# Four buffers for scores made in advance, another queue for their stores, later low halves, earlier high halves

### What does this kernel compute?

```python
# attention: q, k, v are (4, 8, 576, 64)
scores = matmul(q, k^T) / sqrt(64)
kth = 32nd largest score of each row
scores = where(scores >= kth, scores, -1e9)
attn = exp(scores - max); attn = attn / (sum(attn) + 1e-9)
x = matmul(attn, v)                    # laid as (4, 576, 512)
# first MLP, after a Fourier mix
u = x + real(fft over tokens and width of x)
un = (u - mean) / sqrt(var + 1e-6)
x = u + max(un @ w1, 0) @ w2           # 512 -> 2048 -> 512
# second MLP
xn = (x - mean) / sqrt(var + 1e-6) * g
out = x + max(xn @ w1', 0) @ w2'
```

### What was edited?

Scores made in advance get four buffers: the two of before, and two in `un` and `yb`, which are free until the MLP. Their stores are issued by ScalarE, in its own queue, and no longer by the sync engine; TensorE makes them, and ScalarE copies and stores them, one or two slots later in the program. The loads of the first two weight tiles come ahead of the tables. ScalarE makes a weight's high half about a slot earlier. GpSimd's low half of an even weight j waits for the masks of tiles j and j + 1. In the MLP units ScalarE's first high half is made two units in front and the second one unit in front, where both were made one in front.

```diff
@@ -36,6 +36,7 @@
 AHEAD = NT
+ASIDE = 4
 KEPT = TILES - 2 * AHEAD
@@ -246,7 +247,7 @@
         s_ah_ps, s_ah_sb = sem("s_ah_ps"), sem("s_ah_sb")
-        s_ah_st = [sem("s_ah_st0"), sem("s_ah_st1")]
+        s_ah_st = [sem(f"s_ah_st{n}") for n in range(ASIDE)]
         s_ah_in = [sem("s_ah_in0"), sem("s_ah_in1")]
@@ -281,6 +282,17 @@
+        def aside_buffer(e):
+            if e % ASIDE < 2:
+                return aside[:, e % ASIDE, :, :]
+            free = un if e % ASIDE == 2 else yb
+            return free[:, :, :].rearrange("p c d -> p (c d)")[:, 0:2 * S].rearrange("p (a s) -> p a s", a=2)
+        def aside_stored(e):
+            return s_ah_st[e % ASIDE], 16 * (e // ASIDE + 1)
@@ -372,19 +384,15 @@
-            def store_ahead(e):
-                sp.wait_ge(s_ah_sb, e + 1)
-                sp.dma_start(sc_ahead[e], aside[:, e % 2, :, :]).then_inc(s_ah_st[e % 2], 16)
...
             load_ahead(0)
+            for j in range(2):
+                sp.dma_start(wf[:, j, :, :], w_raw[j]).then_inc(s_wraw[j], 16)
             load_ahead(1)
...
             sp.dma_start(alt[:, :], alt_t).then_inc(s_tab, 16)
-            for j in range(2):
-                sp.dma_start(wf[:, j, :, :], w_raw[j]).then_inc(s_wraw[j], 16)
             pair = 2
@@ -395,12 +403,8 @@
                 for m in range(2, SIDE):
-                    if j == (TPP * (m // 2 - 1) + CF + 2 if m % 2 == 0 else TPP * (m // 2) + 1):
+                    if j == (TPP * (m // 2 - 1) + CF + 3 if m % 2 == 0 else TPP * (m // 2) + 2):
                         load_ahead(m)
-                if j >= 1:
-                    store_ahead(j - 1)
-            for e in range(2 * KF - 1, AHEAD):
-                store_ahead(e)
             for r in range(WRING):
@@ -445,6 +449,8 @@
             def weights_low(j):
+                if j % 2 == 0:
+                    pool.wait_ge(s_masked, j + 2)
                 pool.wait_ge(s_whigh, j + 1)
@@ -785,8 +791,8 @@
                     values_back(s)
-                if s < AHEAD:
-                    scores_ahead(s)
+                if 0 < s <= AHEAD:
+                    scores_ahead(s - 1)
                 if s == SEAM:
@@ -815,19 +821,23 @@
                 act.wait_ge(s_ah_ps, e + 1)
-                if e >= 2:
-                    act.wait_ge(s_ah_st[e % 2], 16 * (e // 2))
+                if e >= ASIDE:
+                    act.wait_ge(*aside_stored(e - ASIDE))
                 tails = tile_of((KEPT + 2 * e) % NT)[1] == CF
                 src = Big[:, :, 0:HALF].rearrange("p (a b) n -> p a b n", a=2)
-                dst = aside[:, e % 2, :, :].rearrange("p t (a n) -> p t a n", a=2)
+                dst = aside_buffer(e).rearrange("p t (a n) -> p t a n", a=2)
                 if not tails:
...
+            def store_aside(e):
+                act.wait_ge(s_ah_sb, e + 1)
+                nc.scalar.dma_start(sc_ahead[e], aside_buffer(e)).then_inc(s_ah_st[e % ASIDE], 16)
...
                 e = n - KEPT // 2
-                if e < 2:
-                    act.wait_ge(s_ah_st[e], 16 * (AHEAD // 2))
+                if e < ASIDE:
+                    act.wait_ge(*aside_stored(AHEAD - ASIDE + e))
                 first = 2 * n % RING
@@ -901,18 +911,28 @@
                 act.wait_ge(s_m2, KF * (p + 1))
+                if p == 0:
+                    act.wait_ge(*aside_stored(AHEAD - 1))
                 if p > 0:
...
-            def highs(n):
+            def high_1(n):
                 act.wait_ge(s_wraw[raw_buffer(n)], raw_times(n))
...
+            def high_2(n):
                 if n >= WRING:
...
+            def highs(n):
+                if n + 1 < UP:
+                    high_2(n + 1)
+                if n + 2 < UP:
+                    high_1(n + 2)
@@ -935,23 +955,24 @@
             exps(1)
+            weights_high(0)
             for s in range(SLOTS):
...
                     probs_out(s)
-                    if s % 2 == 1 and s <= AHEAD:
-                        scores_aside(s - 1)
+                    if 0 <= s - 2 < AHEAD:
+                        scores_aside(s - 2)
                     if s + RING < KEPT:
...
                     if s % 2 == 0 and s < 2 * KF:
-                        weights_high(s)
+                        weights_high(s + 1)
+                    if 0 <= s - 2 < AHEAD:
+                        store_aside(s - 2)
                     if s % 2 == 0 and s + 2 < TILES and s not in (START[0] - 3, START[0] - 1, START[0] + 1) and not late_exps(s):
...
                         exps(s + 3)
-                    if s % 2 == 0 and s < 2 * KF:
-                        weights_high(s + 1)
                     if s % 2 == 1 and late_exps(s - 1):
@@ -973,10 +994,12 @@
                     x_back(s)
-                if s % 2 == 1 and s < AHEAD:
-                    scores_aside(s)
+                if s % 2 == 1 and s + 1 < 2 * KF:
+                    weights_high(s + 1)
                 if s == START[0] - 1:
-                    highs(0)
+                    high_1(0)
+                    high_2(0)
+                    high_1(1)
                 if s == SEAM:
@@ -989,13 +1012,13 @@
                         relu_out(n)
-                        highs(n + 1)
+                        highs(n)
                         if n == BURST // 2:
...
                 for n in units_at(s):
-                    if s != START[0] and n + 1 < UP:
-                        highs(n + 1)
+                    if s != START[0]:
+                        highs(n)
                     if UP <= n + 2 < NUNITS:
@@ -1135,6 +1158,8 @@
                 dve.wait_ge(s_rstd, p + 1)
+                if p == 0 and j == 0:
+                    dve.wait_ge(*aside_stored(AHEAD - 2))
                 if p > 0:
...
                 nc.vector.tensor_scalar(un[:, j, :], U[:, c, :], mv[:, i, 0:1], rs[:, i:i + 1],
```

### What does the profiler show before the change?

One profiled execution on the slowest core, in us unless ns is written; L12 is line 12 of the kernel. 1 busy time (PEld: TensorE's weight loads), 2 busy tenths in 40 slices (PEclk: granted clock), 3 DMA queues, 4 the chain that ended last, 5 costly groups with the idle time before them and its releaser, 6 DMA issues.

```text
span 1468.7 us, 22740 instructions
## 1 busy us (share of the span) xinstructions
PE 1299.0 (88%) x7944; PEld 1052.0 (72%) x7944; DVE 1179.3 (80%) x2332; ACT 767.3 (52%) x1480; POOL 341.5 (23%) x296
## 2 busy tenths in 40 slices
PE   4678567799999789879988989989999999999999
PEld 3444344477767667668876767877788999989898
DVE  8999999779999998899999899943675454555554
ACT  5556646367766554555563565642345343444433
POOL 3243331012222151122142132230113030121210
PEclk8877888999999899999999999999999999999999
DMA  7778685276656664767764666632344333333342
GB/s 233 283 271 295 247 299 219 63 250 211 211 184 203 207 223 161 249 201 247 232 224 154 213 228 215 217 113 88 101 158 158 129 136 130 124 121 125 119 148 83
DMA packets 113938, 274.33 MB, mean 187 GB/s; under 512 B 29345, under 2 KB 29346, under 8 KB 113826
## 3 DMA queue, kind: packets, MB, share of 16 engines
q1 hardware_dynamic: 107250, 246.92, 48.6%
q10 hardware_dynamic: 5184, 21.24, 4.6%
q0 software_dynamic: 1392, 4.73, 1.0%
HBM read 229.58 MB, written 42.73 MB: 185 GB/s over the span
## 4 chain that ended last, share of the span: by engine, by line
PE 50%; DVE 31%; issue 6%; DMA 5%; ACT 5%; POOL 2%; SPq 1%; ACTq 0%; DVEq 0%
PE Big L689 20%; DVE top L1018 12%; PE Big L672 12%; DVE wk L1030 11%; PE Sp L672 7%; DMA sc_ahead<-U 4%; DVE ex L1037 3%; PE Sp L716 2%; PE Tp L637 1%; PE Tp L643 1%; PE Tp L620 1%; PE Sp L728 1%; ACT wr L921 1%; POOL wr L450 1%; ACT wr L912 1%
## 5 line engine op out<-in xcount | busy, mean ns | idle before, releaser
L689 PE MATMUL Big<-wr,hh 128*128 128x512 f32 x1152 | 363.5, 397 | 0.0
L672 PE MATMUL Big<-uh,wr 128*128 128x256 f32 (+1 forms) x1336 | 308.7, 321 | 26.9 <-ACT wr L912 24.6
L1018 DVE MAX8 top<-wk 128x8 f32<-128x576 f32 x432 | 304.5, 746 | 0.0
L672 PEld LDWEIGHTS Big<-uh,wr 128*128 128x128 f32 x1336 | 226.8, 194 | 54.4 <-ACT wr L912 33.1
L689 PEld LDWEIGHTS Big<-wr,hh 128*128 128x128 f32 x1152 | 218.7, 190 | 42.0
L689 PE MATMUL Big<-wr,hl 128*128 128x512 f32 x576 | 238.8, 415 | 4.6 <-DVE wr L1167 4.4
L1030 DVE MATCH_REPLACE8 wk<-top,wk 128x576 f32<-128x576 f32 x288 | 211.6, 742 | 0.0
L672 PE MATMUL Big<-ul,wr 128*128 128x256 f32 (+1 forms) x668 | 208.5, 312 | 0.0
L456 POOL TENSOR_TENSOR hl<-hf,hh 128x256 fp32r<-128x256 f32 (+1 forms) x111 | 91.9, 828 | 490.2 <-ACT hh L900 490.2
L620 PE MATMUL Tp<-ident,ex 128*128 128x128 f32 x720 | 119.6, 296 | 52.3 <-DVE ex L1037 49.5
L1037 DVE SCALAR_TENSOR_TENSOR ex<-sc,top,ex 128x576 f32<-128x576 f32 x144 | 146.3, 1052 | 16.5 <-ACT ex L839 16.5
(11 more groups left out here) (132 smaller groups left out, 1891.8 us busy)
## 6 DMA issues: line engine op xcount, KB each, us to landing
wf<-in_weights SPq DMA_DIRECT2D x200, 512.0 KB, 4.0
wr<-w_low SPq DMA_DIRECT2D x222, 256.0 KB, 4.0
sc<-in_weights SPq DMA_DIRECT2D x56, 512.0 KB, 3.2
sc_ahead<-U SPq DMA_DIRECT2D x36, 576.0 KB, 6.4
sc<-sc_ahead ACTq DMA_DIRECT2D x36, 576.0 KB, 4.7
w_low<-wr SPq DMA_DIRECT2D x32, 512.0 KB, 6.3
vn<-in_v SPq DMA_DIRECT2D x32, 128.0 KB, 3.5
qT<-in_q SPq DMA_DIRECT2D x8, 288.0 KB, 5.0
```

The costliest lines, as they stand in the source:

```text
L672: last = nc.tensor.matmul(hidden(n), a[:, kd * P:(kd + 1) * P], x[:, kd, 0:P * SIZE[p]], start=(kd == 0 and j == 0), stop=(kd == KD - 1 an ...
L689: last = nc.tensor.matmul(Ac[:, j, :], a[:, n % 2, j * P:(j + 1) * P], w, start=(f == 0 and m == 0), stop=(f == KF - 1 and m == 2))
L1018: nc.vector.max(top[:, s % RING, r, :], src).then_inc(s_top, 1)
```

### What were the times without the change?

| | |
|---|---|
| time, median of 3 runs | 1468.0 us (1467.41 to 1468.99) |
| profiled execution, time / span | 1470.47 / 1468.7 us |
| TensorE busy | 1299.0 us, 88% |
| VectorE busy | 1179.3 us, 80% |
| ScalarE busy | 767.3 us, 52% |
| GpSimd busy | 341.5 us, 23% |
| from 700 to 800 us: TensorE, VectorE, ScalarE busy | 92.20, 98.93, 55.20 us |
| from 1000 to 1468 us: TensorE, VectorE busy | 458.66, 249.11 us |

### What was predicted before the run?

The prediction took VectorE to bound the first stage and to be nearly full in the second. From 1468 us it took 17 for the masks and 3 for the burst: 1448 us, range 1440 to 1459.

### What happened to the run time?

Run time stayed within half a per cent, down by 0.33%.

| | before | after |
|---|---|---|
| median of 20 runs | 1468.57 us (1463.25 to 1473.13) | 1463.44 us (1458.83 to 1472.13) |
| ratio, 95% interval | | 0.9967 (0.9952 to 0.9983) |
| profiled execution, time / span | 1470.47 / 1468.7 us | 1469.69 / 1467.9 us |
| TensorE, VectorE, ScalarE, GpSimd busy | 1299.0, 1179.3, 767.3, 341.5 us | 1299.5, 1173.1, 765.2, 339.4 us |

The kernel became faster by 5 us, where 20 were forecast.

A forecast was written before the change was run, and what follows sets the result against it.

The forecast's parts named there:

- 17 us from the masks: First stage: of the 23 us that GpSimd's low halves cost the masks, 17 were counted as saved by holding them back.
- 3 from the burst: Start of the burst, second stage: having the second unit's first high half ready gives back perhaps 3 us of TensorE's wait.
- VectorE bounds the first stage: While weights are split and scores made in advance, VectorE is busy 49.86 of 50 us; TensorE and ScalarE have room.
- GpSimd's low halves cost the masks about 23 us: Up to 320 us, 44 masks lose up to 26 us to overlap, perhaps 3 from other GpSimd work, leaving 23.
- Low halves that start behind both masks fit under the searches at no cost: First stage: two low halves (4.70 us), held until both masks are out, fit under roughly 10.6 us of searches.
- four buffers and another queue alone bring a microsecond: First stage: ScalarE's 58.3 us behind stores are slack, so these parts alone buy perhaps a microsecond.
- the second stage was put at nothing: Second stage: VectorE is busy 98.93 of 100 us, so most of TensorE's waiting for high halves is slack.
- The strongest way to end slower: Later weight loads hold ScalarE at a high half; VectorE idles 1.5 us a pair, 27 over 18 pairs, giving 1475 us.

### Why was the prediction wrong?

The main cause: the change won 14.7 us of VectorE's time in the first stage (slots 0 to 35, where weights are split and scores are made in advance) and lost 13 to 17 us by the last mask in the second (up to 960 us, where the MLP units run beside the attention), because ScalarE, told to make a unit's first high half two units in front, stood 48 to 64 us behind the loads of those weights with probabilities and scores behind it in its list. With both high halves put back to one unit in front, and all else of the change kept, the kernel took 1454.3 us (0.9880 of before) instead of 1463.4 (0.9967); with that part alone put into the kernel before, that kernel became slower, 1.0036 (1.0009 to 1.0062). By the medians 5.1 us of the lead were left at the end. What was forecast was 1448 us, by 17 us from the masks and 3 from the burst.

- *VectorE bounds the first stage.* Right. It is busy 49.86 of 50 us from 100 to 150 us in both kernels, and the 14.7 us of the stage are VectorE's own: its masks and scalings took 11.0 us less, and it was idle 3.5 us less.
- *GpSimd's low halves cost the masks about 23 us, and 17 of them would be saved.* The cost was real: the first 36 masks took 54.7 us before and 28.9 after, 25.8 less. Six of the 23 us were left out of the forecast because late weights were to push low halves into masks; that didn't happen, as none of the first 36 masks took over 0.81 us. The sum of the stage, 14.7 us, is close to the 17, but by luck, as the next two points show.
- *Low halves that start behind both masks fit under the searches at no cost.* Wrong. The searches cost nothing, but behind their first two MAX8 stands one small instruction, which scales the two maxima. GpSimd, started by the masks, was still running, and this instruction took 1.09 us instead of 0.17 in most pairs, 17.8 us for 18 instead of 3.0, which gave 14.8 of the 25.8 us back. With the low halves made to wait for that instruction too, and the high halves put back, it took 0.17 again and the kernel 1441.6 us (0.9792). I priced the two kinds of search in the trace beside GpSimd, but not the short instruction between them, which hadn't met GpSimd in that stage before. Later in the same trace it had: beside other work of GpSimd five scalings took 0.62 to 1.06 us, the one at 673.86 us 1.06. The page "SBUF — State Buffer" of the Trainium skill, in "Who interferes with whom", says that a `tensor_scalar` whose operands meet certain conditions can take VectorE's second port pair, which GpSimd shares, that an instruction with two SBUF inputs meets a GpSimd instruction that reads, and that whoever comes first holds the pair for the whole instruction. The traces agree: the scaling began at 130.74 us and ended at 131.83 with GpSimd's low half (129.45 to 131.80), masks, with two tensor inputs, reached 2.9 us, and MAX8 and MATCH_REPLACE8, of one input, kept 0.74 us throughout.
- *It is GpSimd's wait that makes the gain; four buffers and another queue alone bring a microsecond.* Wrong in the first half, open in the second. The wait alone in the kernel before left the masks at 52.9 us and the time at 1.0006 (0.9984 to 1.0028): the low halves were late because the high halves were, and a wait does not make anything earlier. The number of buffers indeed brings nothing (both with the high halves put back: with two buffers 0.9893, with four 0.9880). What makes the gain is the rest of the change in the first stage (ScalarE's new order, the stores in its own queue, TensorE's scores a slot later, the first weight loads ahead of the tables): with it and without GpSimd's wait the 36th mask ends at 227.1 us, with the wait at 226.5, before at 241.1. Which of these pieces does it was not tried. I took the change's parts for independent and gave the stage's gain to the part that named it.
- *Earlier high halves bring 3 us in the burst and nothing elsewhere.* This is the step that made the forecast fail: the term of 3 us had the wrong sign, and the second stage was put at nothing because VectorE is 98.93 of 100 us busy there. TensorE's waits for high halves at the burst did go, but ScalarE's list got a wait instead. A unit's raw weight lies in one of two buffers, which comes free when the second high half of the unit two before it is made. With the first high half made two units in front, the load has one slot and no longer two: 6.2 us in the median and not 10.6, at least 2.5 and not 7.4, while buffer to landing took 5.4 in the median and up to 9.8. ScalarE's waits came to 64.0 and 47.9 us in the two profiles of the changed kernel. A VectorE 99% busy seemed safe, but it is fed by ScalarE, and 2.88 us of its idle time stand behind one such wait. In the burst the 3 us did not come either: the lead over the kernel before was 14.7 and 15.1 us ahead of it and 13.1 and 14.6 at the next mask. The part costs 5 us alone (ratio 1.0036) and 12 on top of the rest (1465.8 against 1454.0 us on one chip, the latter with two buffers). Why it costs more there stays open.
- *The strongest way to end slower was ScalarE held by a weight load.* The mechanism was the right one, but it was looked for in the first stage, where ScalarE's high halves waited 3.8 us in all for loads in the changed kernel, and not in the second, where the change put it.

### What carries over to other kernels?

When work of GpSimd is moved away from one instruction of VectorE, list every instruction that it will then run beside, the shortest too: here a scaling of two numbers took back 14.8 of the 25.8 us that the masks had won. Before adding a wait, look at what released the work until now: if it was something later than the new wait, the wait does nothing. And work done further in front on an engine with one ordered list needs its input further in front as well; with two buffers the load's lead shrinks by the step that the work gains, and everything behind it in that list pays.

### What did the runs show of the hardware?

A TENSOR_SCALAR over 128x2 numbers took 0.17 us alone, but in the first stage up to 1.15 in the changed kernel and 1.88 in the one without the wait when a TENSOR_TENSOR of GpSimd over 128x1024 was under way: its length was what was left of the other's 2.35 us. The same GpSimd instruction beside MAX8 or MATCH_REPLACE8 of 576 columns cost VectorE nothing that can be seen (0.74 us each). With both high halves one unit in front, a lead won in the first 240 us reached the end through more than 1200 us in which first VectorE and then TensorE was nearly full: 14.7 us at the 36th mask were 14.3 at the end, and 29.5, where GpSimd waited for the scaling, were 29.1. In two more kernels it changed on the way, in one profile each: 14.9 with two buffers were 18.3, and 14.1 without GpSimd's wait were 12.3.
